# Attention scores as pairs of 64-row products, one per half of the keys

## The chip, the cores and the metric

The kernel runs on 1 core of one Trainium2 chip. The metric is the device time of one execution in microseconds (us). TensorE is PE in the profile (PEld its weight loads), VectorE is DVE, ScalarE is ACT, GpSimd is POOL, SyncE is SP.

## The reference, cut to what matters

```python
# attention, q, k, v: (4 batches, 8 heads, 576 positions, 64)
scores = scale * (q @ k.T)                         # 576 x 576 per head
thresh = max(scores, -1) - tau
scores = where(scores >= thresh, scores, -1e9)
attn = exp(scores - max(scores, -1)); attn /= sum(attn, -1) + 1e-9
x = attn @ v                                       # -> (2304 tokens, 512)
# then a top-1 mixture of 8 experts, h = relu(x @ w1[e]); out = gate * (h @ w2[e]),
# and a two-layer network with a leaky activation, g = f(y @ w_in); out = g @ w_out
```

## The kernel before, in words

The 32 heads are worked off as 16 pairs `n` of two heads (`x` or `h` = 0, 1). The head size is 64, so head 0 of a pair lies in partitions 0 to 63 and head 1 in 64 to 127. The 576 queries of a pair make 5 units `j`: four units of 128 queries with both heads, each head with a product tile of its own, and a tail unit, the last 64 queries of both heads in one tile (`u == MAIN`). A score tile is 128 queries by 576 keys, held in two PSUM banks, one for each half of 288 keys (`s`).

Precision comes from a split. q and k are turned by PE, then ACT copies a rounded part ("hi") out of PSUM (`split` in the scalar block) and DVE computes the rest ("lo", `split` in the vector block). A score needs hi*hi, hi*lo and lo*hi. Before, SyncE copied the parts by DMA into stacked tiles: `q_st` holds the hi of a head in one half of the partitions and the lo in the other, `k_st` holds the same keys in both halves (`spread_q`, `spread_k`: 8 DMAs a pair). One product over 128 rows then gives hi*k and lo*k at once; with the two parts of k a head needs 2 products for each half of the keys, 4 products of 288 columns (the fourth term lo*lo comes along). Only pair 0 doesn't wait for copies: `opening_scores` and `first_scores` take 64-row products of `q_parts(0)` and `k_parts(0)`, three per part of the keys.

Each engine runs its own program, in its written order. PE's loop (`pair` in the tensor block) does in iteration (n, j): the scores of the next unit, head 0 and head 1 (`scores`; head h waits until DVE's `mask` of head h of the unit before is done, for its banks are reused), `turn_out` of the unit three back (a product of `outT` with `turner`), `turn_probs` of head 0 (4 transposes) and the transpose of the last keys, `values` of the unit before (20 products in the two column halves; 10 full ones for a tail unit), `turn_probs` of head 1, and in some iterations `prep`, the turning of a group of q or k of a later pair. The group is given by `group_of`: g = 0 (q, 4 transposes), 1 (k, 4) and 2 (both rests, 2), before in the iterations j = 2, 3, 4. A group waits until DVE has split the one before (one PSUM bank).

DVE's loop does in iteration (n, j): `maxima` of head 0 and 1, `normalise` of the unit four back, a `split` (the group that PE turned two iterations earlier), `mask` of head 0 and 1, `inverse`. In the iteration j = 0 of pairs 1 to 14 the normalise stands behind the masks (`late`). Its result is counted by the semaphore `x_ready`. ACT does `exp_tile` for both heads, `copy_a`, `copy_rest`, `out_copy` and its own split. The output of `turn_out` and the transposes of head 1 share a PSUM bank, so these two lines of `turn_probs` hold them apart:

```python
if h == 1 and UNITS * n + j >= 3:
    pe.wait_ge(x_ready, UNITS * n + j - (3 if is_last(n, j) else 2))
```

UNITS is 5. SyncE issues in its loop the copies of the next pair, one load of expert weights, v, q and k of the pair three on, and the store of the tail.

Of the kernel before, what the change touches and what calls it, by code (L numbers as in the profile page):

```python
# [17 lines left out]
F32 = mybir.dt.float32  # L18
# [7 lines left out]
P = 128  # L26
# [42 lines left out]
Q_LOADS, V_LOADS, SPREADS = 16 * 3, 16 * 4, 16 * 4  # L69
K_LOADS_FIRST, K_LOADS = 16 * 2, 16 * 5  # L70
# [6 lines left out]
def build(nc, q, k, v, tau, emb, moe_tau, w1, w2, w_in, w_out, alpha, out):  # L77
# [8 lines left out]
    with ctx:  # L86
# [55 lines left out]
        q_hi, q_lo = (at(n, [P, WIDE], F32R) for n in ("q_hi", "q_lo"))  # L142
        k_both = at("k_both", [P, 2, SEQ], F32R)
        q_st = [at(f"q_st{i}", [P, 2, WIDE], F32R) for i in range(2)]
        k_st = [at(f"k_st{i}", [P, 2, 2, SEQ], F32R) for i in range(2)]
# [309 lines left out]
        def q_parts(n):  # L455
            return (q_hi, q_lo) if n else (q_st[0][:, 0, :], q_st[0][:, 1, :])

        def k_parts(n):
            return k_both if n else k_st[0][:, 0, :, :]

# [24 lines left out]
        def load_k(eng, n, par):  # L485
# [8 lines left out]
            eng.dma_start(kraw[par][0:TAIL, 1:MAIN + 1, 1, :], main(1, TAIL, P)).then_inc(k_in[par], 16)  # L494

        def spread_q(eng, n, par):

            eng.wait_ge(split_lo, GROUPS_PREP * n + GROUPS_PREP)
            if n >= 2:
                eng.wait_ge(scores_ready, TILES_PAIR * (n - 1))  # L500
            for x in range(2):
                head = slice(x * HEAD, (x + 1) * HEAD)
                for half, part in enumerate((q_hi, q_lo)):
                    eng.dma_start(q_st[par][half * HEAD:(half + 1) * HEAD, x, :].bitcast(F32), part[head, :].bitcast(F32))\
                        .then_inc(q_spread[par], 16)

        def spread_k(eng, n, par):
# [4 lines left out]
            for x in range(2):  # L512
                head = slice(x * HEAD, (x + 1) * HEAD)
                for half in range(2):
                    eng.dma_start(k_st[par][half * HEAD:(half + 1) * HEAD, x, :, :].bitcast(F32),
                                  k_both[head, :, :].bitcast(F32)).then_inc(k_spread[par], 16)
# [12 lines left out]
        def _(sp):  # L529
# [29 lines left out]

            def body(n, par):  # L560
# [17 lines left out]
                if n + 3 < PAIRS:  # L578
                    sp.wait_ge(qk_turned, GROUPS_PREP * (n + 2))
                    load_q(sp, n + 3, 1 - par)  # L580
                    load_k(sp, n + 3, 1 - par)
                if n:
                    sp.wait_ge(x_ready, UNITS * n)
                    store_tail(sp, n - 1, (0, 1))

# [179 lines left out]
        def _(pe):  # L765
# [26 lines left out]
            def first_scores(j, h):  # L792

                rows = slice(h * HEAD, (h + 1) * HEAD) if j < MAIN else slice(0, P)
                queries, keys = q_parts(0), k_parts(0)
                for s in range(2):
# [3 lines left out]
                    for i, (q, k, (lo, hi, at_k)) in enumerate(jobs):  # L800
                        last = mm(bank[:, S_BANK[h] + s, lo:hi], queries[q][rows, j * P:(j + 1) * P],
# [3 lines left out]
            def opening_scores():  # L805

                queries, keys = q_parts(0), k_parts(0)
                order = ((0, 0), (1, 0), (0, 1))
                for a, (q, k) in enumerate(order):
# [4 lines left out]
                    for h in range(2):  # L814
                        rows = slice(h * HEAD, (h + 1) * HEAD)
                        for s in range(2):
                            first = s * HALF - h * TAIL
                            parts = [(0, HALF, first)] if first >= 0 else [(0, TAIL, MAIN * P), (TAIL, HALF, 0)]
                            for i, (lo, hi, at_k) in enumerate(parts):
                                last = mm(bank[:, S_BANK[h] + s, lo:hi], queries[q][rows, 0:P],  # L820
# [5 lines left out]
            def scores(n, par, half, j, h):  # L826
# [16 lines left out]
                for s in range(2):  # L843
                    dst = bank[:, s_bank(n, j, h) + s, 0:HALF]
                    jobs = []
                    for x in ((0, 1) if u == MAIN else (h,)):
                        for part in range(2):
                            keys = k_st[par][:, x, part, :]
                            if x == h:
                                jobs.append((x, dst, keys[:, s * HALF:(s + 1) * HALF]))  # L850
                            elif s == 0:
                                jobs.append((x, dst, keys[:, TAIL:TAIL + HALF]))
                            else:
                                jobs.append((x, dst[:, 0:HALF - TAIL], keys[:, TAIL + HALF:SEQ]))
                                jobs.append((x, dst[:, HALF - TAIL:HALF], keys[:, 0:TAIL]))
                    for i, (x, to, keys) in enumerate(jobs):
                        last = mm(to, q_st[par][:, x, u * P:(u + 1) * P], keys, i == 0, i == len(jobs) - 1)
# [358 lines left out]
        def _(act):  # L1216
# [13 lines left out]
            def split(n, par, g, b=QK_BANK):  # L1230
# [3 lines left out]
                if n >= 2 and g < 2:  # L1234
                    act.wait_ge((k_spread if g else q_spread)[1 - par], spreads(n - 1))
                q_to, k_to = q_parts(n)[0], k_parts(n)
# [5 lines left out]
                nc.scalar.activation(k_to[:, 0, MAIN * P:SEQ], bank[:, b, P:P + TAIL], ACT.Copy).then_inc(split_hi, 1)  # L1242
# [21 lines left out]
            def pair(n, par, half):  # L1264
                for j in range(UNITS):
# [7 lines left out]
                    if (n, j) == (0, 1):  # L1273
                        split(1, 1, 2)
                    if started:
# [5 lines left out]
                    if job and (n, j) != (0, 1):  # L1281
# [149 lines left out]
        def _(dve):  # L1431
# [40 lines left out]
            def split(n, par, g, b=QK_BANK):  # L1472
# [3 lines left out]
                (q_from, q_to), k_at = q_parts(n), k_parts(n)  # L1476
# [4 lines left out]
                if g:  # L1481
                    own, cols = (slice(MAIN * P, SEQ), slice(P, P + TAIL)) if g > 1 else (slice(0, MAIN * P),) * 2
# [90 lines left out]
            def pair(n, par, half):  # L1573
                for j in range(UNITS):
# [276 lines left out]
```

## Time and profile before

| | |
|---|---|
| median of 3 runs | 1029.69 us (1026.33 to 1032.87) |
| profiled execution, its own time | 1027.02 us |
| its span in the profile | 1025.3 us |
| granted TensorE clock, mean | 0.994 |
| attention stage (first to last score product) | 8.9 to 323.5 us |
| PE busy / DVE busy / ACT busy / POOL busy | 1011.0 / 527.1 / 391.5 / 337.8 us |

The span is what the profiler saw of the execution; the time has 1.7 us around it. In a timeline a row is a run of like instructions: its first start, the time from there to its last end, and how many. Starts of PE rows can be compared; their ends overlap with the next ones, since products are pipelined.

### The profile page before, as it was taken

How to read it: one execution, taken by the hardware profiler on the slowest of the kernel's cores; microseconds unless marked ns; L12 is line 12 of the kernel's file. 1: busy time of each engine (PE TensorE's matmuls, PEld its weight loads, DVE VectorE, ACT ScalarE, POOL GpSimd, SP SyncE). 2: the span in 40 equal slices, each digit the busy share in tenths (PEclk: the TensorE clock that was granted, in tenths of full speed). 3: DMA queues.
4: the chain of work that ended last, by engine and by line, in shares of the span. 5: the costliest groups of instructions: out<-in, count | busy, mean ns of one | idle time of the engine just before them, and what ended most of it. 6: DMA issues, size and time to landing. Idle time of an engine off the chain costs nothing.

```text
span 1025.3 us, 19581 instructions
## 1 busy us (share of the span) xinstructions
PE 1011.0 (99%) x6557; PEld 890.6 (87%) x6558; DVE 527.1 (51%) x1202; ACT 391.5 (38%) x814; POOL 337.8 (33%) x446
## 2 busy tenths in 40 slices
PE   8999999999999999999999999999999999999997
PEld 7889998898898788888888889999999999999996
DVE  5888888888888322222222227544444344344342
ACT  5777777777776232322223223221111111111111
POOL 2333344222113799799765551010010100100101
PEclk9999999999999899999999999999999999999999
DMA  5866776776652755566454344100000000000000
GB/s 133 215 157 162 174 203 172 187 189 166 156 138 78 264 176 207 166 203 205 140 196 168 108 148 128 31 32 31 1 31 31 22 10 31 31 0 0 31 1 31
DMA packets 103744, 116.69 MB, mean 114 GB/s; under 512 B 70380, under 2 KB 70412, under 8 KB 103156
## 3 DMA queue, kind: packets, MB, share of 16 engines
q1 hardware_dynamic: 88548, 87.83, 31.3%
q10 hardware_dynamic: 10976, 13.67, 4.3%
q0 software_dynamic: 4144, 14.20, 3.9%
q8 instruction: 45, 0.74, 0.3%
q14 instruction: 31, 0.25, 0.1%
HBM read 68.53 MB, written 19.12 MB: 85 GB/s over the span
## 4 chain that ended last, share of the span: by engine, by line
PE 97%; DVE 1%; DMA 0%; issue 0%; ACT 0%; SPq 0%; POOLq 0%; POOL 0%; DVEq 0%
PE bank L767 84%; PE bank L770 13%; DMA taus<-in_moe_tau 0%; DVE neg_max L1454 0%; DVE probs L1462 0%; POOLq L86 0%; DVE q_st L1479 0%; POOL out L760 0%; SPq L476 0%; ACT probs L1222 0%; DVE k_st L1483 0%; ACT o_row L1418 0%; ACT q_st L1238 0%; DVE q_lo L1479 0%; DVE k_both L1483 0%
## 5 line engine op out<-in xcount | busy, mean ns | idle before, releaser
L767 PE MATMUL bank<-x_hi,ring 128*128 128x384 f32 x768 | 210.5, 337 | 0.0
L767 PE MATMUL bank<-ring,g_hi 128*128 128x512 f32 x576 | 179.1, 392 | 0.0
L1395 ACT ACTIVATE g_hi<-act 128x384 fp32r<-128x384 f32 x96 | 50.4, 525 | 297.2 <-DVE act L1810 294.8
L668 POOL TENSOR_TENSOR ring<-stage,ring 128x2048 fp32r<-128x2048 f32 x32 | 147.3, 4604 | 4.8 <-POOL ring L666 0.2
L767 PEld LDWEIGHTS bank<-x_hi,ring 128*128 128x128 f32 x768 | 140.3, 188 | 3.5
L1807 DVE TENSOR_SCALAR neg<-bank,alpha_col 128x384 f32<-128x384 f32 x96 | 59.1, 616 | 149.5 <-PE bank L767 149.5
L767 PE MATMUL bank<-x_lo,ring 128*128 128x384 f32 x384 | 128.9, 336 | 0.0
L1454 DVE TENSOR_REDUCE neg_max<-bank 128x1 f32<-128x576 f32 x144 | 104.4, 753 | 40.0 <-PE bank L767 39.0
L767 PEld LDWEIGHTS bank<-ring,g_hi 128*128 128x128 f32 x576 | 106.8, 188 | 18.7 <-DVE g_lo L1758 0.3
L1222 ACT ACTIVATE probs<-bank,neg_max 128x576 f32<-128x576 f32 x144 | 103.3, 742 | 51.0 <-DVE neg_max L1454 51.0
L767 PE MATMUL bank<-k_st,q_st 128*128 128x288 f32 (+5 forms) x696 | 114.4, 306 | 1.5 <-DVE probs L1462 1.3
L1462 DVE SCALAR_TENSOR_TENSOR probs<-bank,thresh,probs 128x576 f32<-128x576 f32 x144 | 112.5, 814 | 2.6 <-ACT probs L1222 1.1
L767 PE MATMUL bank<-ring,g_lo 128*128 128x512 f32 x288 | 113.7, 395 | 0.0
L760 POOL DMA_INDIRECT out<-o_row,meta x18 | 17.6, 980 | 279.2 <-ACT o_row L1418 276.2
L767 PE MATMUL bank<-ring,hT_hi 128*128 x336 | 107.3, 400 | 0.0
L1714 DVE TENSOR_TENSOR xT_lo<-bank,xT_hi 128x512 fp32r<-128x512 f32 x21 | 14.5, 691 | 177.3 <-ACT xT_hi L1305 177.3
L767 PE MATMUL bank<-probsT,vraw 128*64 128x128 f32 (+1 forms) x1440 | 105.3, 279 | 0.0
L767 PEld LDWEIGHTS bank<-k_st,q_st 128*128 128x128 f32 (+1 forms) x696 | 93.6, 188 | 10.8 <-DVE probs L1462 8.9
L767 PE MATMUL bank<-ring,xT_hi 128*128 x320 | 100.2, 395 | 0.2 <-ACT xT_hi L1305 0.2
L770 PE MATMUL bank<-ident,probs 128*128 128x128 f32 x656 | 98.3, 278 | 0.0
L767 PEld LDWEIGHTS bank<-probsT,vraw 128*64 128x64 f32 (+1 forms) x1440 | 88.6, 144 | 10.7 <-issue 10.6
L770 PEld LDWEIGHTS bank<-ident,probs 128*128 128x128 f32 x656 | 75.0, 141 | 8.8 <-issue 6.1
(189 smaller groups left out, 1419.6 us busy)
## 6 DMA issues: line engine op xcount, KB each, us to landing
stage<-in_moe_w SPq DMA_DIRECT2D x26, 1024.0 KB, 5.5
k_st<-k_both SPq DMA_DIRECT2D x60, 288.0 KB, 4.9
x_row<-x_sorted ACTq DMA_DIRECT2D x23, 296.0 KB, 3.1
stage<-in_moe_w SPq DMA_DIRECT2D x12, 512.0 KB, 6.4
y_sorted<-y_row ACTq DMA_DIRECT2D x21, 256.5 KB, 3.2
q_st<-q_hi SPq DMA_DIRECT2D x30, 160.0 KB, 2.8
q_st<-q_lo SPq DMA_DIRECT2D x30, 160.0 KB, 2.9
qraw<-in_q SPq DMA_DIRECT2D x16, 256.0 KB, 3.3
```

Of the source, the lines that this page charges most:

```text
L668: nc.gpsimd.tensor_tensor(lo, src, hi.bitcast(F32), ALU.subtract).then_inc(piece_lo, 2)
L760: pool.indirect_dma_start(out, IndirectOffsetOnAxis(ap=rows[:, t, META:META + 1], axis=0), o_row[tt][:, :], None).then_inc(o_stored[tt], 16)
L767: return nc.tensor.matmul(dst, lhsT, rhs, start=start, stop=stop)
L770: return nc.tensor.transpose(dst, src, ident[0:n, 0:n])
L1222: nc.scalar.activation(probs[(UNITS * n + j) % 2][:, h * SEQ:(h + 1) * SEQ].rearrange("p (s n) -> p s n", s=2), bank[:, s_bank(n, j, h):s_ ...
L1395: nc.scalar.activation(g_hi[f % 3][:, :], act2[f % 2][:, :], ACT.Copy).then_inc(g_hi_ready, 1)
L1454: V.reduce_max(neg_max[:, j, h:h + 1], bank[:, s_bank(n, j, h):s_bank(n, j, h) + 2, 0:HALF], AXIS.XY, negate=True)\
L1462: V.scalar_tensor_tensor(out=own, in0=bank[:, s_bank(n, j, h):s_bank(n, j, h) + 2, 0:HALF], scalar=thresh[:, j, h:h + 1], in1=own, op0=ALU ...
L1714: V.tensor_tensor(lo, bank[:, 4, :].rearrange("p (c n) -> p c n", c=DC), hi.bitcast(F32), ALU.subtract).then_inc(xs_lo, 1)
L1807: V.tensor_scalar(neg[f % 2][:, :], bank[:, f % 2, 0:GN], 0.0, alpha_col[:, f:f + 1], ALU.min, ALU.mult)\
```

## The change

- The stacked tiles go. The splits write to double-buffered tiles in the heads' own partitions, `q_own`, `k_own`. SyncE copies only what is missing in the other half of the partitions: `q_other` (all queries of a head) and `k_other` (half of its keys): 4 DMAs a pair where there were 8. One small load of k is added (6 for 5).
- `scores`: a head takes three products for each half of the keys, and product i of key half 0 runs in array rows 0 to 63, that of key half 1 in rows 64 to 127: 6 products of 64 rows and 288 columns for 4 of 128 rows. The tail unit has 12 for 10.
- `group_of`: the groups are turned in iterations j = 2, 4 and 0. DVE splits them at j = 4 (after the masks), 1 and 2 (before the masks).
- DVE's late normalise moves from iteration j = 0 to j = 1.
- ACT splits q at j = 4 ahead of its copies and no longer waits for the spreads. SyncE stores the tail ahead of the loads for the pair three on.

```diff
+        q_own, k_own, q_other = ([at(f"{n}{i}", [P, 2, WIDE], F32R) for i in range(2)] for n in ("q_own", "k_own", "q_other"))
+        k_other = [at(f"k_other{i}", [P, 2, HALF + TAIL], F32R) for i in range(2)]
...
-            if (n, j) == (0, 0):
-                return 1, 2
-            m, g = n + 2, j - 2
-            return (m, g) if g >= 0 and m < PAIRS else None
+            if j == 0:
+                return (n + 1, 2) if n + 1 < PAIRS else None
+            g = {2: 0, 4: 1}.get(j)
+            return (n + 2, g) if g is not None and n + 2 < PAIRS else None
...
             for x in range(2):
-                head = slice(x * HEAD, (x + 1) * HEAD)
-                for half, part in enumerate((q_hi, q_lo)):
-                    eng.dma_start(q_st[par][half * HEAD:(half + 1) * HEAD, x, :].bitcast(F32), part[head, :].bitcast(F32))\
-                        .then_inc(q_spread[par], 16)
+                head, other = (slice(r * HEAD, (r + 1) * HEAD) for r in (x, 1 - x))
+                eng.dma_start(q_other[par][other, :, :].bitcast(F32), q_own[par][head, :, :].bitcast(F32)).then_inc(q_spread[par], 16)
...
+                order = ((0, 0), (0, 1), (1, 0))
+                for x in xs:
+                    for i, (q, k) in enumerate(order):
+                        for half in range(2):
+                            rows = slice(half * HEAD, (half + 1) * HEAD)
+                            own = x == half
+                            queries, keys = (q_own, k_own) if own else (q_other, k_other)
+                            at_k = (half * HALF if own else 0) + (TAIL if x != h else 0)
+                            last = mm(bank[:, b + half, 0:HALF], queries[par][rows, q, u * P:(u + 1) * P],
+                                      keys[par][rows, k, at_k:at_k + HALF], x == xs[0] and i == 0, x == xs[-1] and i == 2)
...
-                    late = j == 0 and 0 < n < PAIRS - 1
+                    late = j == 1 and 0 < n < PAIRS - 1
                     if not (static(n) and j < 4) and not late:
                         normalise(*((n, j - 4) if j >= 4 else (n - 1, j + UNITS - 4)))
-                    if job:
+                    if job and job[1]:
                         split(job[0], job[0] % 2, job[1])
...
                     for h in heads_of(n, j):
                         mask(n, j, h)
+                    if job and not job[1]:
+                        split(job[0], job[0] % 2, 0)
                     if late:
-                        normalise(n - 1, UNITS - 4)
+                        normalise(n - 1, UNITS - 3)
```

## Rows read from the trace of the kernel before

**Rows 1.** The page: busy time of the engines; DVE's maxima with their idle time.

```profile
PE 1011.0 (99%) x6557; PEld 890.6 (87%) x6558; DVE 527.1 (51%) x1202; ACT 391.5 (38%) x814; POOL 337.8 (33%) x446
...
L1454 DVE TENSOR_REDUCE neg_max<-bank 128x1 f32<-128x576 f32 x144 | 104.4, 753 | 40.0 <-PE bank L767 39.0
```

**Rows 2.** Timeline of PE over one period of five iterations: start, length, form, count.

```profile
249.74 1.30 PE L767 MATMUL bank<-k_st,q_st 128*128 128x288 f32 x8
250.88 0.41 PE L767 MATMUL bank<-turner,outT 128*128 128x144 f32 x2
251.13 0.71 PE L770 MATMUL bank<-ident,probs 128*128 128x128 f32 x5
251.77 1.31 PE L767 MATMUL bank<-probsT,vraw 128*64 128x128 f32 x20
...
253.36 1.53 PE L767 MATMUL bank<-k_st,q_st 128*128 128x288 f32 x8
254.73 0.41 PE L767 MATMUL bank<-turner,outT 128*128 128x144 f32 x2
254.98 0.71 PE L770 MATMUL bank<-ident,probs 128*128 128x128 f32 x5
255.52 1.28 PE L767 MATMUL bank<-probsT,vraw 128*128 128x128 f32 x10
256.64 0.60 PE L770 MATMUL bank<-ident,probs 128*128 128x128 f32 x4
...
265.11 1.41 PE L767 MATMUL bank<-k_st,q_st 128*128 128x288 f32 x10
266.35 0.49 PE L767 MATMUL bank<-turner,outT 128*128 128x144 f32 x2
...
269.41 0.38 PE L767 MATMUL bank<-k_st,q_st 128*128 128x288 f32 x1
```

**Rows 3.** Timeline of PE in two narrow windows near 249.8: last transpose, first product.

```profile
249.72 0.27 PE L770 MATMUL bank<-ident,kraw 128*128 128x128 f32 x1
...
249.74 0.38 PE L767 MATMUL bank<-k_st,q_st 128*128 128x288 f32 x1
```

**Rows 4.** Timeline of PE and of PEld, 9.9 to 10.6: pair 0, both row halves.

```profile
9.92 0.62 PE L767 MATMUL bank<-k_st,q_st 64*128 64x288 f32 x5
...
9.92 0.41 PEld L767 LDWEIGHTS bank<-k_st,q_st 64*128 64x128 f32 x5 [0.25 <-DVE k_st L1483]
```

**Rows 5.** Timeline of PEld, 17.8 to 18.6: six products of one row half.

```profile
17.88 0.83 PEld L767 LDWEIGHTS bank<-k_st,q_st 64*128 64x128 f32 x6 [1.19 <-DVE probs L1462]
```

**Rows 6.** Timeline of PE near 8.9: from full array to 64 rows.

```profile
8.69 0.28 PE L767 MATMUL bank<-ident 128*128 128x128 f32 x1
...
8.90 0.40 PE L767 MATMUL bank<-k_st,q_st 64*128 64x288 f32 x1
```

**Rows 7.** Timeline of PE near 26.1: from 64 rows back to the full array.

```profile
25.82 0.29 PE L767 MATMUL bank<-k_st,q_st 64*128 64x288 f32 x1
26.04 0.33 PE L770 MATMUL bank<-ident,probs 128*128 128x128 f32 x1
```

**Rows 8.** Groups by form, 100 to 380: two kinds of weight load (busy, mean ns).

```profile
L770 PEld LDWEIGHTS bank<-ident,probs 128*128 128x128 f32 x483 | 55.0, 140 | 6.1 <-issue 4.1 <-DVE probs L1462 1.9
...
L767 PEld LDWEIGHTS bank<-turner,outT 128*128 128x128 f32 x124 | 19.5, 189 | 0.0
```

**Rows 9.** Timeline of DVE, 249.7 to 258.7: iterations j = 0 and 1.

```profile
250.56 1.42 DVE L1454 TENSOR_REDUCE neg_max<-bank 128x1 f32<-128x576 f32 x2 [1.13 <-PE bank L767]
251.89 0.68 DVE L1483 TENSOR_TENSOR k_both<-bank,k_both 128x512 fp32r<-128x512 f32 x1
...
253.96 0.30 DVE L1493 TENSOR_TENSOR X<-bank,row_inv 128x144 f32<-128x144 f32 x1
...
255.61 0.30 DVE L1493 TENSOR_TENSOR X<-bank,row_inv 128x144 f32<-128x144 f32 x1
```

**Rows 10.** The page: the DMA issues of the copies (KB each, us to landing).

```profile
k_st<-k_both SPq DMA_DIRECT2D x60, 288.0 KB, 4.9
```

More of the change, by code:

```diff
@@ L453, in pieces_before @@
             return e * 32 + 16 * (c // 4 + 1) - 48
[L455 to L459, printed above, removed]
         def k_loads(n):
@@ L512, in spread_k @@
             for x in range(2):
[L513 to L516, printed above, removed]
+                head, other = (slice(r * HEAD, (r + 1) * HEAD) for r in (x, 1 - x))
+                lo, hi = (0, HALF + TAIL) if x else (HALF, SEQ)
+                eng.dma_start(k_other[par][other, :, 0:hi - lo].bitcast(F32), k_own[par][head, :, lo:hi].bitcast(F32))\
+                    .then_inc(k_spread[par], 16)
         def store_tail(eng, n, heads):
@@ L800, in first_scores @@
                     for i, (q, k, (lo, hi, at_k)) in enumerate(jobs):
-                        last = mm(bank[:, S_BANK[h] + s, lo:hi], queries[q][rows, j * P:(j + 1) * P],
+                        last = mm(bank[:, S_BANK[h] + s, lo:hi], queries[rows, q, j * P:(j + 1) * P],
                                   keys[rows, k, at_k:at_k + hi - lo], i == 0, i == len(jobs) - 1)
@@ L819, in opening_scores @@
                             for i, (lo, hi, at_k) in enumerate(parts):
-                                last = mm(bank[:, S_BANK[h] + s, lo:hi], queries[q][rows, 0:P],
+                                last = mm(bank[:, S_BANK[h] + s, lo:hi], queries[rows, q, 0:P],
                                           keys[rows, k, at_k:at_k + hi - lo], a == 0 and i == 0,
@@ L842, in scores @@
                 u = unit_at(n, j)
[L843 to L857, printed above, removed]
+                b = s_bank(n, j, h)
+                xs = (0, 1) if u == MAIN else (h,)
+                order = ((0, 0), (0, 1), (1, 0))
[8 more added lines that the diff above has]
+                                      keys[par][rows, k, at_k:at_k + HALF], x == xs[0] and i == 0, x == xs[-1] and i == 2)
                 last.then_inc(scores_ready, 1)
@@ L1233, in split @@
                 act.wait_ge(qk_turned, GROUPS_PREP * n + g + 1)
[L1234 to L1236 removed]
+                q_to, k_to = q_own[par][:, 0, :], k_own[par]
                 if g < 2:
@@ L1274, in pair @@
                         split(1, 1, 2)
+                    if j == MAIN and n + 2 < PAIRS:
+                        split(n + 2, par, 0)
                     if started:
@@ L1280, in pair @@
                     job = group_of(*before(n, j)) if started else None
-                    if job and (n, j) != (0, 1):
+                    if job and (n, j) != (0, 1) and job[1]:
                         split(job[0], job[0] % 2, job[1])
@@ L1475, in split @@
                 dve.wait_ge(split_hi, GROUPS_PREP * n + g + 1)
-                (q_from, q_to), k_at = q_parts(n), k_parts(n)
+                (q_from, q_to), k_at = (q_own[par][:, a, :] for a in range(2)), k_own[par]
                 if g != 1:
```

27 lines of the change are left out of this document (13 added, 14 removed).

## The prediction

> **What bounds the kernel now.** I read the page first: PE is busy 99% of the span, and DVE, ACT and POOL are far below [rows 1]. In the attention stage, where the change is, DVE is the second engine, and its maxima stood idle for 39 us waiting for PE's scores [rows 1]: DVE waits for PE, not the reverse. Then I read PE's timeline over one period of five iterations [rows 2]. From 249.74 to 269.41 it takes 19.67 us, and the periods from pair 1 to pair 14 repeat it to some hundredths. The reader is to take differences of starts: the score block of iteration j = 4 takes 250.88 - 249.74 = 1.14 us for 8 products, the output turn 0.25, five transposes 0.64, the values 1.24. There is one kind of wait: in iteration j = 0 the same score block takes 254.73 - 253.36 = 1.37, and in j = 1 as much (28 such blocks). The 0.23 us is PE waiting for the mask of head 1, which DVE reaches late because a split stands ahead of its masks. So a period is some 19.2 us of PE work and 0.46 us of waits. What is saved or added in PE's work counts in full; what DVE delays counts only where PE has nothing left.
>
> **The score products.** Eight products started in 1.14 us, but the first is recorded before its weights are in: it took 0.38 where the products of the pair take 0.29, so its data began at 249.83 [rows 2, 3]. From there to the next block is 1.05 us, so a product costs 0.131 to 0.133 us. Two heads cost 8 x 0.133 = 1.06 us. After the change a head has six products in two row halves. Do the halves run side by side? Pair 0 shows it: five 64-row products (three of 288 columns, one of 64, one of 224; two of them in one half, three in the other) took 0.62 us from the first record to the last end, and their five weight loads 0.41 us [rows 4]. In one file, loads 0.11 apart and products 0.133 or 0.11 apart, they would end after 0.11 + 3 x 0.133 + 2 x 0.11 + 0.16 = 0.89 us. As two files the longer one ends after 0.11 + 2 x 0.11 + 0.29 = 0.62 us, as measured. So a pair of products costs what one did. Twelve products are six pairs, 0.80 us: the change saves 2 x 0.133 = 0.27 us in each of 60 main units. The tail unit's block is 0.10 longer than a main one [rows 2], 1.16 us, and becomes 0.80: it saves 0.36 in 15 units. For the pitch of a pair the bounds are 0.122 (288 columns need 0.120 at the full 2.4 GHz that the stage is granted, nearly without a gap) and 0.142 (the block's 1.14 over 8); I take 0.133, since it is the pitch within one half too: six loads in one row half took 0.83 us, (0.83 - 0.19) / 5 = 0.13 each [rows 5, 8].
>
> One rule speaks against this. The Trainium skill ("TensorE: Matmul & The Clock Gate", Part 3, The mechanism) says that weight loads overlap with running matmuls only where the row group differs; then each product of a half would wait for its own load, some 0.24 us a pair, and 75 units would be 75 x 6 x 0.11 = 50 us slower, about 1100. The trace disagrees with that reading: the loads of one half follow each other at 0.13 [rows 5].
>
> **Entering and leaving the 64-row form.** The score block stands between blocks that use the full array, so each unit changes form twice more than before. In the full form, data of the first score product began 249.83 - 249.72 = 0.115 us after the start of the last transpose [rows 3]. In pair 0 the last full product started at 8.69; the 64-row product was recorded at 8.90 and took 0.40, so its data began at 9.01: 0.31 us, 0.195 more [rows 6]. Back: last score product 25.82, transpose recorded at 26.04 with 0.33 where 0.27 is usual, so data at 26.10: 0.28 for 0.133, 0.145 more [rows 7]. After the change it is the output turn that follows, whose load takes 189 ns where the transposes' takes 140 [rows 8]: 0.195. Together 0.39 us a unit. The bounds: the values, which change form in the columns, lengthen the transposes ahead of them from 0.54 to 0.64 us [rows 2], 0.10 each way, 0.20 in all; and 0.25 each way if a semaphore or a second load adds to it. I take 0.39, from the very form. Net: a main unit -0.27 + 0.39 = +0.12, a tail unit -0.36 + 0.39 = +0.03, a period 4 x 0.12 + 0.03 = +0.53 us. The saving is more than eaten.
>
> The Trainium skill ("TensorEngine Tiling (Array Packing)", Key Properties) says that a change of tiling mode, not of the tile alone, drains TensorE. By that rule, the trace agrees: the load stands 0.21 us behind the last product's start in either direction [rows 6, 7].
>
> **The moved groups and the removed waits.** The transposes of `prep` are the same ten a pair, in other iterations: nothing. At j = 0 DVE no longer splits ahead of its masks, so the 0.23 wait goes there. At j = 1 it goes too, for the reason below. At j = 2 DVE splits group 2 (about 0.4 us) ahead of its masks: the mask of head 1 then ends about when PE's head 1 is due, I count 0.05. So -0.46 + 0.05.
>
> **The late normalise.** This is the large term. `turn_probs` of head 1 in PE's iteration (n, 0) waits for x_ready >= 5n - 2, that is for the normalise of unit (n-1, 2). DVE does this one in its iteration j = 1. Before, it stood directly behind the two maxima: it ended at 255.91, and PE came at 256.64, no wait [rows 2, 9]. After, it stands behind a split of k and both masks. How late is that? The same chain stood before in DVE's iteration j = 0, where the late normalise was: maxima at 250.56, split of k at 251.89, two masks, normalise 253.96 to 254.26: 3.70 us from the first maximum to its end [rows 9]. There nobody missed it, since PE's iteration (n-1, 4) has no head 1, and the output turn that asks for it comes at 254.73. Count from the moment when data of the score block of iteration (n, 0) begin. The first maximum began 250.56 - 249.83 = 0.73 after it, now a product less, 0.60. Normalise done at 0.60 + 3.70 = 4.30, seen by PE at 4.35. PE comes to the transposes of head 1 after six pairs 0.80, leaving 0.195, output turn 0.25, transposes 0.54 and tail values 1.12 [rows 2]: 2.90. It waits 1.45 us. Behind the waiting instruction are queued four transposes, group 2 and the scores of the next unit, so DVE starves afterwards and nothing is made up; DVE being ahead is why the wait at j = 1 goes. Bounds: 1.2 (DVE done 0.1 sooner, PE later) and 1.8 (the form changes cheaper, so that PE comes sooner, and DVE slower). It happens for n = 1 to 14.
>
> **The rest.** SyncE issues 20 DMAs a pair for 23. Group 2 is split an iteration later, so the copies start some 3.8 us later; but two copies of q and two half-sized ones of k need about 2.7 us of issues and, by the 4.9 us of a k copy [rows 10], land 7.6 us after the split, while PE needs them some 9 us after it. Covered, with 1 to 2 us to spare; without the cover each pair would lose what is missing. q and k of the pair three on are loaded behind the tail's store, with over 10 us in hand. ACT's early split of q takes the place of the exp that a tail unit lacks. Pair 0's products are the same. All this: 0.
>
> **Sum.** 14 periods x (0.53 - 0.46 + 0.05 + 1.45 = 1.57) = 22.0 us, and the last pair 0.5 without the stall: +22.5. The later stages are bound by PE from their start and move along. On the profiled execution's 1027.0 (span 1025.3 and 1.7 around it) this gives 1049.5; the median of the runs stands 2.7 above that execution, so on the median it would be 1052. I say 1050. A measurement of this kernel can tell about 1% from no change.
>
> **The rivals.**
> 1. *No stall* (the normalise isn't waited for as I read it, or DVE comes in time): against it the count above, for it only a slip of mine in the semaphore count. Then 1.57 becomes 0.53 - 0.46 + 0.25 (the waits for masks come back in part) = 0.3: +5, about 1033, within 1%. Chance 0.11.
> 2. *Faster*: the form changes cost nothing where loads and products of the two halves can start by themselves, and the stall is not there. It decides if a unit's change costs under 0.27 and the wait stays under some tenths. Then PE's work is 19.2 - 4 x 0.27 - 0.36 = 17.8 us a period; DVE's own work (9 maxima and 9 masks at some 0.7, splits, normalises) is near 17.6, so about 18.3 remains: 15 x -1.35 = -20, 1008. Against it rows 6 and 7. Chance 0.06. With free form changes but the stall, the two cancel: 1027 to 1030; chance 0.04.
> 3. *The halves don't run side by side* in the steady stage, so that it doesn't do what it says: 12 x 0.133 = 1.60 for 1.06, and with the form changes +0.9 a unit: 1027 + 69 + 15 = about 1110. Against it rows 4. Chance 0.03. The skill's rule on loads, 1100: chance 0.02.
> 4. *The clock falls* in the stalls (14 gaps of 1.5 us) or the copies come late: some 1 us or more a pair, 1065. Chance 0.04.
>
> **How the numbers follow.** The forecast has 0.70. Its bounds: form changes at 0.20 a unit take 14 us off and give 1.5 back in stall; a pitch of 0.122 takes 4 off, of 0.142 adds 4; the stall's bounds are -3.5 and +5; form changes at 0.5 add 8. These reach from 1034 to 1061, and with the parts of rivals 1 and 4 in it that is 8 in 10. Slower by over 1% (over 1040): 0.66 of the forecast's 0.70 and rivals 3 and 4, with some of rival 1, 0.77. Within 1%: 0.16. Faster: 0.07.
>
> **What would show it.** Right: score blocks of 64-row products with six pairs in 0.80 us; PEld idle near 0.17 us ahead of each block and behind it; once a period PE idle near 1.4 us ahead of the transposes of head 1, released by DVE's normalise; no wait of 0.23 for masks; a period of 21.2 us. Wrong: no idle released by the normalise (rival 1), score blocks of 1.6 us (rival 3), a block and its surroundings under 1.06 us (rival 2), waits ahead of the first scores of a pair released by a DMA (rival 4). The weakest number is the form change, read from two single events in pair 0.

## The result and the profile after

The changed kernel takes 1047.74 us, the median of 4 runs (1045.8 to 1053.26); the kernel before took 1029.85 in as many runs beside it (1026.33 to 1032.87). The ratio is 1.0184 with a 95% interval of 1.0133 to 1.0235: slower by 1.8%. The profiled execution of after took 1045.8 us, its span is 1044.1, and its mean granted clock 0.996. Each ratio in this document compares a kernel with executions of before that ran beside it, whose medians lie between 1026.57 and 1029.85; one execution of before at a mean granted clock of 0.751, 1243.65 us, is in none of them.

The page has the engines' busy time, and DVE's maxima with the idle time ahead of them:

```profile
PE 1010.3 (97%) x6827; PEld 870.3 (83%) x6828; DVE 529.0 (51%) x1202; ACT 393.4 (38%) x814; POOL 338.1 (32%) x446
...
L1446 DVE TENSOR_REDUCE neg_max<-bank 128x1 f32<-128x576 f32 x144 | 103.3, 753 | 49.5 <-PE bank L762 48.4
```

PE is busy for as long as before, 1010 us, in a span 19 us longer [rows 1]. So the loss isn't work but gaps: PE's idle time grows from 14.3 to 33.8 us. DVE, which might have been the engine that is late, waits even longer for PE than before (48.4 us for 39.0). The view of waits, PE from 40 to 310 us, has a single row (us in total, times, longest):

```profile
PE bank L765 <- DVE X L1485: 17.6, 13, 1.4
```

The same view of before has no row at all. PE's timeline of the stretch that answers to [rows 2], from the score block of iteration j = 4 to that of j = 1 (start, length, form, count, idle time before):

```profile
264.24 0.40 PE L762 MATMUL bank<-k_own,q_own 64*128 64x288 f32 x1
...
265.01 0.29 PE L762 MATMUL bank<-k_own,q_own 64*128 64x288 f32 x1
265.23 0.51 PE L762 MATMUL bank<-turner,outT 128*128 128x144 f32 x2
...
268.05 0.40 PE L762 MATMUL bank<-k_own,q_own 64*128 64x288 f32 x1
268.05 0.40 PE L762 MATMUL bank<-k_other,q_other 64*128 64x288 f32 x1
268.29 0.29 PE L762 MATMUL bank<-k_own,q_own 64*128 64x288 f32 x1
268.29 0.29 PE L762 MATMUL bank<-k_other,q_other 64*128 64x288 f32 x1
...
268.82 0.29 PE L762 MATMUL bank<-k_own,q_own 64*128 64x288 f32 x1
269.04 0.51 PE L762 MATMUL bank<-turner,outT 128*128 128x144 f32 x2
269.38 0.71 PE L765 MATMUL bank<-ident,probs 128*128 128x128 f32 x5
269.93 1.28 PE L762 MATMUL bank<-probsT,vraw 128*128 128x128 f32 x10
272.61 0.63 PE L765 MATMUL bank<-ident,probs 128*128 128x128 f32 x4 [1.40 <-DVE X L1485]
...
273.39 0.40 PE L762 MATMUL bank<-k_own,q_own 64*128 64x288 f32 x1
```

Four things are to be seen. First, an own and an other product start at the same moment. Data of the first pair begin at 268.05 + 0.40 - 0.29 = 268.16, the last product starts at 268.82, five pairs on: 0.13 each. Second, the block from 264.24 to 265.23 takes 0.99 us where the eight products took 1.14 [rows 2]; the first products' data begin at 264.24 + 0.40 - 0.29 = 264.35, the turn's at 265.23 + 0.51 - 0.41 = 265.33 (a turn in the full form is 0.41 long [rows 2]), 0.32 behind the last score product. Third, what was saved is paid around the block: 0.35 us from turn to transposes for 0.25. Fourth, the tail values (269.93) are followed at 272.61, 2.68 later, where it was 1.12 [rows 2]: a gap of 1.56 us, released by DVE's normalise. The next score block of j = 0 starts at 289.18 (a row not shown), so this period takes 289.18 - 268.05 = 21.13 us for 19.67, 1.46 more.

DVE's timeline in the same stretch answers to [rows 9]:

```profile
268.75 1.42 DVE L1446 TENSOR_REDUCE neg_max<-bank 128x1 f32<-128x576 f32 x2 [0.54 <-PE bank L762]
270.09 0.68 DVE L1475 TENSOR_TENSOR k_own<-bank,k_own 128x512 fp32r<-128x512 f32 x1
270.69 0.81 DVE L1454 SCALAR_TENSOR_TENSOR probs<-bank,thresh,probs 128x576 f32<-128x576 f32 x1
...
271.43 0.81 DVE L1454 SCALAR_TENSOR_TENSOR probs<-bank,thresh,probs 128x576 f32<-128x576 f32 x1
...
272.16 0.30 DVE L1485 TENSOR_TENSOR X<-bank,row_inv 128x144 f32<-128x144 f32 x1
```

Maxima, split of k, two masks, and only then the normalise that PE has been waiting for since 271.05. The row 272.61 of PE begins 0.15 behind its end, 272.46.

From the first tail values of pair 1 to those of pair 15 PE took 275.10 us before and 295.30 after, +20.2 in 14 periods. The spans differ by 18.8, since the profiled execution of after reached those first tail values 1.4 us sooner (37.16 for 38.51, rows not shown), though its first score product came 1.1 us later (9.96 for 8.90). Its granted clock was 1.00 from 15 to 25 us, where before had 0.83.

### The profile page after: what moved, and what is told of

Its sections match the earlier page's. It is cut to its first block, busy times and chain, and to the rows that moved or that the text cites. A ratio compares the mean times of both kernels' runs of the same rounds, so it can differ in the third digit from the quotient of the medians.

```text
span 1044.1 us, 20048 instructions
## 1 busy us (share of the span) xinstructions
PE 1010.3 (97%) x6827; PEld 870.3 (83%) x6828; DVE 529.0 (51%) x1202; ACT 393.4 (38%) x814; POOL 338.1 (32%) x446
## 2 busy tenths in 40 slices
DMA packets 102065, 104.18 MB, mean 100 GB/s; under 512 B 70620, under 2 KB 74492, under 8 KB 101476
## 4 chain that ended last, share of the span: by engine, by line
PE 91%; DVE 5%; issue 2%; DMA 1%; POOL 0%; ACT 0%; POOLq 0%; DVEq 0%
PE bank L762 79%; PE bank L765 12%; DVE neg_max L1446 2%; DVE probs L1454 2%; DMA x_sorted<-X,pos 0%; DVE X L1485 0%; DVE k_own L1475 0%; DMA x_row<-x_sorted 0%; DVE q_own L1471 0%; POOLq L86 0%; POOL out L755 0%; DVE r_prod L1556 0%; ACT probs L1214 0%; ACT o_row L1410 0%; ACT q_own L1228 0%
## 5 line engine op out<-in xcount | busy, mean ns | idle before, releaser
L1446 DVE TENSOR_REDUCE neg_max<-bank 128x1 f32<-128x576 f32 x144 | 103.3, 753 | 49.5 <-PE bank L762 48.4
L762 PEld LDWEIGHTS bank<-probsT,vraw 128*64 128x64 f32 (+1 forms) x1440 | 87.7, 143 | 10.6 <-issue 10.4
L762 PE MATMUL bank<-k_own,q_own 64*128 64x288 f32 (+1 forms) x516 | 89.7, 310 | 1.4 <-DVE probs L1454 1.4
L762 PEld LDWEIGHTS bank<-k_own,q_own 64*128 64x128 f32 (+1 forms) x516 | 69.4, 185 | 14.7 <-issue 10.3
```

Source lines behind the costliest of these rows:

```text
L762: return nc.tensor.matmul(dst, lhsT, rhs, start=start, stop=stop)
L1446: V.reduce_max(neg_max[:, j, h:h + 1], bank[:, s_bank(n, j, h):s_bank(n, j, h) + 2, 0:HALF], AXIS.XY, negate=True)\
```

## The experiments

All of them compute the whole reference. "Period" is the time from the first score product of an iteration j = 0 to that of the next pair, read from PE's timeline. The ratios are to executions of before beside each experiment, so they can't be worked out from the first row's median.

| | median, us | ratio to before (95%) | period, us |
|---|---|---|---|
| before | 1029.85 | | 19.67 |
| after | 1047.74 | 1.0184 (1.0133 to 1.0235) | 21.13 |
| 1 after, nothing late | 1028.94 | 1.0007 (0.9991 to 1.0024) | 19.73 |
| 2 after, late at j = 0 | 1029.44 | 1.0008 (0.9994 to 1.0022) | 19.73 |
| 3 before, late at j = 1 | 1045.7 | 1.0185 (1.0151 to 1.0218) | 20.92 |
| 4 after, half behind half | 1048.93 | 1.0202 (1.0172 to 1.0233) | 21.18 |
| 5 experiment 1, turn between heads | 1049.0 | 1.0218 (1.0203 to 1.0234) | 21.17 |
| 6 before, turn between heads | 1040.65 | 1.0144 (1.0128 to 1.0161) | 20.64 |
| 7 experiment 1, values last | 1044.66 | 1.0189 (1.0164 to 1.0213) | 20.76 |
| 8 experiment 6, nothing late | 1037.43 | 1.0103 (1.0087 to 1.0118) | 20.37 |
| 9 products and copies alone | 1030.67 | 1.0032 (1.0019 to 1.0045) | 19.90 |
| 10 before, rests split later | 1026.52 | 0.9990 (0.9974 to 1.0006) | mostly 19.4 or 20.0 |
| 11 experiment 10, k copied first | 1053.63 | 1.0255 (1.0234 to 1.0276) | 20.4 to 23.9 |

### 1 to 3: the late normalise

My theory was that the late normalise makes all of the loss and the products nearly none; the rival, that the form changes of the array cost it. Experiment 1 takes the late normalise out of after, experiment 2 puts it where before had it, experiment 3 does the opposite: before, with only this step moved.

In after, for experiment 1:

```diff
-                    late = j == 1 and 0 < n < PAIRS - 1
+                    late = False
```

In after, for experiment 2:

```diff
-                    late = j == 1 and 0 < n < PAIRS - 1
+                    late = j == 0 and 0 < n < PAIRS - 1
...
-                        normalise(n - 1, UNITS - 3)
+                        normalise(n - 1, UNITS - 4)
```

In before, for experiment 3:

```diff
-                    late = j == 0 and 0 < n < PAIRS - 1
+                    late = j == 1 and 0 < n < PAIRS - 1
...
-                        normalise(n - 1, UNITS - 4)
+                        normalise(n - 1, UNITS - 3)
```

> The changed kernel, but no normalise is moved behind the masks: in iteration j = 1 it stands behind the two maxima again. My theory: the wait of 1.56 us of the transposes of head 1 in iteration j = 0 (13 or 14 times) goes; DVE is then later at the masks of head 1, since a split stands ahead of them at j = 1 and 2, and waits of 0.2 to 0.3 us come back at two score blocks. A period of 21.13 us becomes 19.7 to 20.0, the time falls by 16 to 20 us, to 1028 to 1031. Rival (the stall only hides other waits, and DVE sets the pace): the period stays above 20.8, the time above 1043.

> The changed kernel with the late normalise back at j = 0, where it was before. My theory: within 3 us of the kernel without any late normalise, 1027 to 1031, since at j = 0 no split stands ahead of the masks any more and nobody asks for the result early. Rival (what costs is the late normalise as such, wherever it stands): near 1047.

> The kernel before with this one edit of the change, the late normalise moved from j = 0 to j = 1. My theory: the transposes of head 1 of iteration j = 0 wait for it, by the rows of before until about 257.85 where they came at 256.64: 1.2 us, less the mask wait of 0.24 at j = 1 that it covers: +1.0 us a period, 1042 to 1045. Rival (the stall comes from the new split schedule, not from the place of the normalise): no change, 1030.

Both ways give the same answer. Without the late step the new products and the new schedule take what before took, 1.0007. The late step alone, with not one product changed, makes before slower by 1.85%, as much as the whole change by the ratio, and 1.25 us a period where the whole change costs 1.46. Experiment 3's timeline of PE has after's gap:

```profile
205.02 1.28 PE L767 MATMUL bank<-probsT,vraw 128*128 128x128 f32 x10
207.41 0.63 PE L770 MATMUL bank<-ident,probs 128*128 128x128 f32 x4 [1.11 <-DVE X L1493]
207.79 1.32 PE L767 MATMUL bank<-k_st,q_st 128*128 128x288 f32 x8
208.95 0.41 PE L767 MATMUL bank<-turner,outT 128*128 128x144 f32 x2
```

207.41 - 205.02 = 2.39 for 1.12: a stall of 1.27. The block behind it takes 1.16 where [rows 2] have 1.37: PE's wait for DVE at j = 1 is gone, as predicted; that it goes because DVE runs ahead during the stall is the reading that fits. In return, from the group of j = 4 to the block of j = 0 it takes 0.57 us where it was 0.35 (rows not shown), a wait that the forecast didn't have. In experiment 1, without the stall, PE's wait at j = 1 is there, in the middle of a block:

```profile
204.30 0.39 PE L762 MATMUL bank<-k_other,q_other 64*128 64x288 f32 x1
...
204.67 0.29 PE L762 MATMUL bank<-k_own,q_own 64*128 64x288 f32 x1
205.02 0.40 PE L762 MATMUL bank<-k_other,q_other 64*128 64x288 f32 x1
```

Head 0 ends its third pair at 204.67, head 1 begins at 205.02 and not at 204.80, and its first product is 0.40 long for 0.29: another 0.11 until data flow. That is 0.33 in all; the block takes 1.32 (204.30 to 205.62) for 0.99. Experiment 2 has the same blocks. The periods differ by 21.13 - 19.73 = 1.40 us: the stall of 1.56, less the 0.33 of mask wait at j = 1, and 0.12 that comes in at j = 2 (that block takes 1.12 for 0.99, rows not shown), 1.35 in all; some 0.03 more is in the transposes behind the stall.

### 4: does the written order of the halves matter?

```diff
-                    for i, (q, k) in enumerate(order):
-                        for half in range(2):
+                    for half in range(2):
+                        for i, (q, k) in enumerate(order):
```

> The changed kernel with the order of the products turned round: first the three products of key half 0, then the three of half 1. If the halves of the array start by themselves, whatever the written order, and only the order within a half is kept: within 3 us of the changed kernel, 1047. If products start in the written order and only a neighbour in the other half can run beside one, a head has at most one or two products beside another: 4 or 5 steps of 0.13 us for 3, +0.13 to 0.26 us a head, +18 to +35 us, 1065 to 1083, less what the stall takes up.

It makes a difference of 0.05 us a period, no more. The weight loads of a block in its trace (PEld):

```profile
203.41 0.18 PEld L762 LDWEIGHTS bank<-k_own,q_own 64*128 64x128 f32 x1 [0.17 <-issue]
203.42 0.18 PEld L762 LDWEIGHTS bank<-k_other,q_other 64*128 64x128 f32 x1
203.52 0.19 PEld L762 LDWEIGHTS bank<-k_own,q_own 64*128 64x128 f32 x1
203.53 0.19 PEld L762 LDWEIGHTS bank<-k_other,q_other 64*128 64x128 f32 x1
203.66 0.19 PEld L762 LDWEIGHTS bank<-k_own,q_own 64*128 64x128 f32 x1
```

The first k_other is written three products behind the first k_own, and its load starts 10 ns later. Within a half the written order is kept, across the halves it isn't, and interleaving them by hand gains at most those 0.05 us.

### 5, 6 and 8: the price of a form change

A "form" here is how a product uses the array: full, the row form (64 rows, the new scores) or the column form (64 columns, the values). Experiment 5 adds form changes: on top of experiment 1 it puts the output turn, a full product, between the scores of the two heads. Experiment 6 is its control, the same move in before, where all products are full; 8 is the control without the late step, since 6 had a wait for it.

```diff
-                    if more and not is_tail(nxt[0], nxt[3]):
-                        scores(*nxt, 1)
                     if not (static(n) and j < 3):
                         turn_out(*((n, j - 3) if j >= 3 else (n - 1, j + UNITS - 3)))
+                    if more and not is_tail(nxt[0], nxt[3]):
+                        scores(*nxt, 1)
```

> The changed kernel without a late normalise (period 19.73 us), and PE's output turn moved between the scores of head 0 and of head 1: the same instructions, but two more changes between the 64-row form and the full array in each main unit. My theory, 0.39 us for the two: 4 x 0.39 less the mask wait of 0.33 that the moved turn covers = +1.2 us a period, +17 us, about 1046. Rival (a form change costs no more than the usual gap and something else in the stage took the saving): no change or some us faster by the covered wait, 1024 to 1029.

> Control for the run before: the same move of the output turn in the kernel before, whose products all use the full array. No form changes are added; the mask waits of 0.23 us at two score blocks a period are partly covered. Theory: -0.2 to -0.4 us a period, 1022 to 1027. Rival (the move itself costs, by its waits for DVE): 1030 or more.

> The kernel before with the output turn between the heads and no late normalise: at j = 0 the turn no longer asks for a normalise that stands behind the masks. Theory: the waits at the score blocks of j = 0 and j = 1 fall from 0.23 us to below 0.1 each, -0.3 to -0.5 us a period, 1021 to 1025. Rival (DVE is then what sets the pace in these two iterations): within 1 us of the move alone.

Experiment 5 came near the expectation (+1.44 us a period for +1.2, 1049.0 for 1046), but its controls didn't: they should have gained 0.2 to 0.5 us a period and cost 0.97 and 0.70. The order itself costs, then. In experiment 6 an output turn at j = 0 stands in front of head 1 and waits for the late normalise:

```profile
198.11 0.78 PE L767 MATMUL bank<-k_st,q_st 128*128 128x288 f32 x4
198.73 0.41 PE L767 MATMUL bank<-turner,outT 128*128 128x144 f32 x2
198.88 0.78 PE L767 MATMUL bank<-k_st,q_st 128*128 128x288 f32 x4
199.50 0.71 PE L770 MATMUL bank<-ident,probs 128*128 128x128 f32 x5
...
201.84 0.80 PE L767 MATMUL bank<-k_st,q_st 128*128 128x288 f32 x4
202.89 0.48 PE L767 MATMUL bank<-turner,outT 128*128 128x144 f32 x2 [0.25 <-DVE X L1493]
```

Experiment 8 removes that wait and 0.27 us of the 0.97; most of the rest are longer waits of PE: some 0.5 us ahead of the block of j = 0, which the trace puts down to DVE's mask (before had 0.16 there), 0.3 ahead of that of j = 1 (0.08), and 0.36 within that of j = 2, where before had none. I put them down to DVE getting the scores of head 1 later, without having shown it. The period of experiment 5 therefore gives no price. Blocks without a wait do. In experiment 6 that is the block of j = 4: it takes 199.50 - 198.11 = 1.39 us against 1.38 in before (1.14 and 0.25 [rows 2]); the move alone costs 0.01. In experiment 5 it is the block of j = 0, the one ahead of the tail values:

```profile
206.51 0.40 PE L762 MATMUL bank<-k_own,q_own 64*128 64x288 f32 x1
...
206.88 0.29 PE L762 MATMUL bank<-k_other,q_other 64*128 64x288 f32 x1
207.10 0.51 PE L762 MATMUL bank<-turner,outT 128*128 128x144 f32 x2
207.54 0.40 PE L762 MATMUL bank<-k_other,q_other 64*128 64x288 f32 x1
...
208.14 0.66 PE L765 MATMUL bank<-ident,probs 128*128 128x128 f32 x4
```

It takes 208.14 - 206.51 = 1.63 for 0.99 + 0.35 = 1.34 in experiment 1. To that add what the transposes behind it take until the values, 0.60 for 0.55 (208.74 - 208.14, a row not shown, and 269.93 - 269.38 in after). The block of j = 1 takes 1.63 and 0.69 for 0.64. The blocks of j = 2 and 4 take 1.80 to 1.81, with a wait of 0.2 ahead of the turn. So two more form changes cost 1.63 - 1.34 + 0.05 = 0.34 us, of which the move may be 0.01, where the prediction's prices, 0.195 to enter and 0.145 to leave toward a transpose, give 0.34.

### 7: give one of the changes back

The values too change the form of the array, in its columns. Experiment 7 puts them directly ahead of the scores, for one change in place of two, on top of experiment 1; on DVE the normalise goes between the maxima.

```diff
-                    values_before(n, par, half, j)
+                    own_form = more and j
+                    if not own_form:
+                        values_before(n, par, half, j)
...
+                    if own_form:
+                        values_before(n, par, half, j)
...
                     maxima(n, j, 0)
-                    if not is_tail(n, j):
-                        maxima(n, j, 1)
...
                         normalise(*((n, j - 4) if j >= 4 else (n - 1, j + UNITS - 4)))
+                    if not is_tail(n, j):
+                        maxima(n, j, 1)
```

> The changed kernel without a late normalise, and PE's values moved behind the transposes of head 1 and the turning of groups in iterations j = 1 to 4, so that values (column form) and scores (row form) touch: three form changes a main unit for four, the count of instructions as before; DVE does the normalise between the two maxima, so that the earlier transposes don't wait for it. Theory: a change saved is 0.15 us, 4 x 0.15 = 0.6 us a period: 19.1 us, -8 us, 1019 to 1022, faster than both kernels. Rival (going from column form to row form costs as much as both changes through the full array): 1028, no gain; or the transposes wait for DVE instead: 1030 and more.

It missed by over 2%, and on the slow side. The change itself behaves: the values are followed by scores without a detour, though going from the column form to the row form is not free, with 0.31 us from the start of the last value product to the scores' data, the same as from the full form. What the order loses is the PE work behind which DVE's work was hidden. PE has two new waits in each period, and the transposes behind the turn take 1.21 to 1.44 us for 1.08 (0.55 and 0.53) where nothing waits:

```profile
PE bank L765 <- DVE x_tail_sb L1498: 3.1, 13, 0.2
PE bank L765 <- DVE X L1489: 2.2, 13, 0.2
```

and score blocks at j = 0, 1 and 2 take 1.20 to 1.34 for 0.99. Two edits were made in one kernel, so which of them loses how much stays open.

### 9: the products and copies alone

The new tiles, copies and products, with the groups, the splits and the late step where before had them; in ACT too, whose split of q goes back behind its copies and waits for the last scores of the pair.

```diff
-            if j == 0:
-                return (n + 1, 2) if n + 1 < PAIRS else None
-            g = {2: 0, 4: 1}.get(j)
-            return (n + 2, g) if g is not None and n + 2 < PAIRS else None
+            m, g = n + 2, j - 2
+            return (m, g) if g >= 0 and m < PAIRS else None
...
-                    if job and job[1]:
+                    if job:
                         split(job[0], job[0] % 2, job[1])
...
-                    if job and not job[1]:
-                        split(job[0], job[0] % 2, 0)
```

> The new tiles, copies and score products with the old schedule: groups turned in iterations j = 2, 3, 4, split where they were, late normalise at j = 0; ACT waits for the last scores of the pair before it writes q. Theory: the form changes less the saved products add 0.35 to 0.5 us of PE work a period, and the waits for masks at j = 0 and 1 stay at 0.5 to 0.7, for DVE's chain is as long as before: a period of 19.9 to 20.2 us, +3 to +7 us, 1030 to 1034. Rival (the new products are worth something by themselves, the schedule spoils it): at or under the kernel before, 1022 to 1027.

1.0032, and a period of 19.90: with the old schedule the new products cost 0.23 us a period net, waits for masks included, and moving the groups (experiment 2, 19.73) gains 0.17 back. The timeline of an iteration without waits, j = 2, shows how little is between the two kernels:

```profile
202.94 0.40 PE L762 MATMUL bank<-k_own,q_own 64*128 64x288 f32 x1
...
207.18 0.40 PE L762 MATMUL bank<-k_own,q_own 64*128 64x288 f32 x1
```

4.24 us from block to block; before took 265.11 - 260.99 = 4.12 for the same iteration (the second number is of a row not shown).

### 10 and 11: a better place for before's rests

If the waits for masks are what before pays, its split of the rests (group 2), which stands ahead of the masks at j = 1, can go behind them. Experiment 11 lets SyncE issue the copies of k ahead of those of q as well.

```diff
-                    if job:
+                    if job and job[1] < 2:
                         split(job[0], job[0] % 2, job[1])
...
+                    if job and job[1] == 2:
+                        split(job[0], job[0] % 2, 2)
...
+                    spread_k(sp, n + 1, 1 - par)
                     spread_q(sp, n + 1, 1 - par)
-                    spread_k(sp, n + 1, 1 - par)
```

> The kernel before, and DVE splits group 2 behind the masks of its iteration (j = 1) instead of ahead of them. Theory: the waits of PE for the masks at j = 1 (0.24 us at the block, some 0.08 ahead of it) go, nobody asks for the group early, the copies start 1.5 us later and still land in time: -0.3 us a period, -4 us, faster than both kernels by 0.4%. Rival (the wait moves to the next block, as DVE is behind by the same work): no change.

> The kernel before with group 2 split behind the masks, and SyncE issues the four large copies of k ahead of the four of q. In the run before this one some periods were 20.0 us and some 19.38: a wait of 0.6 us ahead of the first scores of a pair, while the k copies, issued last, were landing. Theory: the copies are the cause, the small ones of q land sooner after the last issue (2.8 for 4.9 us), all ordinary periods become 19.4: -0.3 us a period against before, -4 us, a ratio of 0.996. Rival (the wait has another cause): periods of 20.0 remain, a ratio of 0.999.

Ordinary periods of experiment 10 are 0.29 us shorter, but some have a new wait, ahead of the first scores of a pair (PEld's timeline):

```profile
176.39 0.69 PEld L767 LDWEIGHTS bank<-k_st,q_st 128*128 128x128 f32 x5 [0.61 <-issue]
```

SyncE's timeline shows the copies of k issued from 167.48 on, directly behind those of q:

```profile
165.00 0.46 SPq L504 DMA_DIRECT2D q_st<-q_hi  x1
...
167.48 3.35 SPq L515 DMA_DIRECT2D k_st<-k_both  x4
```

The last of them alone, in the view of the tile `k_st` from 169.6 to 170.8:

```profile
L515 SPq DMA_DIRECT2D k_st<-k_both x1: 1325/1325/1325, 169.5 to 169.5; - x1
...
DMA to landing us min/median/max: 6.8/6.8/6.8
```

It landed at 169.5 + 6.8 = 176.3, where a k copy takes 4.9 on the mean [rows 10], and the weight load of the new pair starts at 176.39. The wait names no releaser, but this one is the late copy's. The other periods of about 20 us (the blocks at 116.99, 235.82 and 274.95) show 0.4 to 0.7 us at the same place, and the trace has no landing for their k copies; for them the cause is inferred. Over all it is 0.999 where 0.996 was expected, which can't be told from before. Experiment 11 was meant to take that wait away and made things worse by 2.5%: the parts of q have one buffer, and the next split waits until they are copied. The view of waits, 40 to 310:

```profile
ACT q_hi L1238 <- DMA q_st<-q_lo: 38.6, 13, 3.8
...
DVE q_lo L1479 <- ACT q_hi L1238: 26.7, 13, 2.8
...
PE bank L770 <- DVE q_lo L1479: 14.0, 12, 2.0
```

Read together, these three rows are one chain: a copy holds up ACT, ACT holds up DVE, and DVE holds up PE's next group (12 or 13 times each). That buffer is what the change does away with, and nothing of before used the room.

## Why the prediction came out

The predicted time, 1050, stands 2.3 above the median, and each larger term can be read in the trace.

- **Pairs of products.** They run side by side at 0.132 us; I had 0.133. Rival 3 and the 1100 by the rule on weight loads are out. The Trainium skill ("TensorE: Matmul & The Clock Gate", Part 3, The mechanism) lets a load overlap with a running product only in another row group. By that sentence alone, the trace disagrees: loads of k_own, all in one half, stand 0.11 and 0.14 apart in experiment 4, while a product runs for 0.29. The same section also lets a load go ahead into a background weight buffer, and with that the trace agrees; the prediction took up only the first half.
- **Form changes.** Entry 0.31 from the last full product to the data of the first score product, as read from pair 0; leaving 0.32, where the next product of the same form would come after 0.133. Experiment 5's block gives 0.34 for a pair of changes, as computed. The weakest number of the prediction, from two single events, held.
- **The net of products and forms.** Predicted +0.12 a main unit, measured +0.12 (experiment 9). The tail unit was mis-sized: predicted +0.03. From score block to transposes it takes 0.99 + 0.35 = 1.34 us in after against 266.68 - 265.11 = 1.57 in before (the first number is of a row not shown), -0.23, and its entry costs +0.17 (the group of k ahead of it 0.53 for 0.36 in experiment 9): -0.06. I had charged the turn behind a tail with leaving the form, 0.195, though it had taken 0.33 us to the transposes in before already [rows 2]. So +0.53 a period is really 4 x 0.12 - 0.06, some +0.43.
- **The waits that go.** Mis-sized too: 0.46 was what shows in the score blocks. Before had two more, hidden in the rows ahead of a block. From the last rest at 253.18 to the score block of j = 0 at 253.36 are 0.18 us, where 0.02 is enough [rows 3]; and the last transposes of j = 0 take 0.44 (256.64 to 257.08) where experiment 10, with its earlier masks, takes 0.36. No view names what released PE in these two, and no run took the first away by itself. With them before had 0.7 us of waits a period. All of it is gone in after, and 0.12 is new at j = 2, for the 0.05 foreseen.
- **The stall.** Normalise done 4.30 us after the data of the block: 272.46 - 268.16 = 4.30. PE at the transposes after 2.90: 271.05 - 268.16 = 2.89. The gap is 1.56 for 1.45: DVE's end was seen 0.15 later, where I allowed 0.05. Experiment 3 shows the same mechanism with the old products, 1.27, since PE comes later there.
- **The sum.** +1.46 a period for +1.57. With the terms as measured: 0.43 - 0.70 + 0.12 + 1.56 = 1.41; the 0.05 left has no term. The forecast put forms and products 0.10 too high and the waits that go 0.24 too low, both toward slower; the new wait, the stall and the rest, 0.07 + 0.11 + 0.05, stood against them. The mechanism was right, but that the sum came within 0.11 is in part luck. For the profiled execution the forecast was 1049.5 and the time 1045.8: 14 x 0.11 = 1.5 of that is the period, 1.4 the sooner start, and the other 0.8 has no term.
- **Covers.** The copies are in time: PE waits for no DMA in the attention stage, and the last copy of a pair lands 0.8 to 2.9 us ahead of the first scores (1 to 2 foreseen). The least is that of the scores at 158.43, whose last copy landed at 151.4 + 6.2 = 157.6. They are fewer bytes, 104.18 MB over the whole kernel for 116.69; no view shows an engine that waited for a copy in the attention stage of before, so I count no gain for it.
- **Rival 1** (no stall) is what experiments 1 and 2 are: predicted +0.3 a period and +5 us, measured +0.06 and +1 to +2; by the terms above it is 0.43 - 0.70 + 0.33 = 0.06.
- **Rival 2** fell with the form changes, which cost 0.39 a unit and not under 0.27. **Rival 4** fell: the granted clock is 1.00 from 50 to 335 us, and no copy is late.

What the runs don't settle: the order of turn and head 1 costs 0.70 us a period in experiment 8, and I showed only where, not why. Nor do they settle which of experiment 7's two edits loses what.

## What to carry to other kernels

A step on an engine with time to spare is free only until its first reader: before moving it, find the instruction that waits for its semaphore and count both chains from a common event, as here 4.30 us against 2.90. That alone was worth 1.8%. When PE is full, a smaller count of products is worth what remains after the form changes around the block; in a block of six pairs, 0.27 us saved met 0.39 of changes. And a control with the same move in the unchanged kernel is worth its run: without experiments 6 and 8 the 1.44 us of experiment 5 would have passed for the price of form changes.

## What the runs showed of the hardware

- **Each half keeps an order of its own.** Products of the other half start 10 ns behind the first even when two more of the first half are written between them (experiment 4: 203.42 and 203.43).
- **A change from the column form to the row form costs what one from the full form does**, 0.31 us from the last product's start to the first data, against 0.12 within the full form [rows 3] (experiment 7).
- **The first 35 us differ from one execution to the next.** In the windows view, columns: busy time of PE, PEld, DVE, ACT, POOL, then the granted clock, the DMA share and GB/s. After:

```profile
15.00:25.00 10.00, 9.05 (x86) 7.80 (x84) 8.58 (x22) 5.88 (x13) 1.18 (x7) 1.00 0.68 157
```

and experiment 1:

```profile
15.00:25.00 10.00, 9.73 (x62) 8.57 (x62) 8.14 (x19) 5.24 (x11) 1.35 (x7) 0.61 0.62 144
25.00:35.00 10.00, 10.00 (x66) 8.38 (x62) 4.47 (x19) 3.11 (x7) 0.59 (x3) 0.53 0.93 236
```

The program is the same at that point, and from 10 to 15 us both had a clock of 1.00, with PE busy for 4.38 and 4.31 of the 5 us. From 25 to 35 us experiment 1 has a clock of 0.53, the lower level of 1.2 GHz for nearly all of it, and the work of pair 1 comes some 7 us later. What chooses isn't seen in the traces. It is nearly as large as the spread of the runs of before (1025 to 1033, the longest with the lowest mean clock of these, 0.988), and it is why the period, not the span, is compared here: experiment 1's profiled span is 1031.9 although its period is as short as experiment 2's, whose span is 1025.7.
- **Idle gaps of up to 1.4 us didn't lower the clock**: the view of after has 13 of them from 40 to 310 us, and the windows view has a granted clock of 1.00 from 50 to 335.
